# A causal convolution and two two-layer networks: the first tile's main convolution as fp32 diagonal products on TensorE

**Profile.** The page is one execution under the profiler, slowest core; times in us unless marked ns, Lnnn a source line. Parts: engine busy times, 40 slices in busy tenths (PEclk is TensorE's granted clock), DMA queues, the critical chain, the costliest instruction groups (busy, mean ns, idle before and its releaser), DMA issues.

```text
span 2235.5 us, 52659 instructions
## 1 busy us (share of the span) xinstructions
PE 2218.7 (99%) x19504; PEld 2086.1 (93%) x19504; DVE 1812.3 (81%) x2945; ACT 1446.2 (65%) x2547; POOL 0.7 (0%) x5
## 2 busy tenths in 40 slices
PE   7999999999999999999999999999999999999999
PEld 6999999999999999999999999999999999999998
DVE  8978888788887788887888878888778887788876
ACT  5766666666666666666666666666666666666665
POOL 0000000000000000000000000000000000000000
PEclk9999999999999999999999999999999999999999
DMA  3111000110001101101101011010110010110100
GB/s 111 53 34 33 16 26 24 33 33 16 26 24 33 33 18 29 28 24 33 33 14 28 24 33 33 16 26 24 33 33 16 26 30 27 33 27 20 28 17 25
DMA packets 37287, 65.54 MB, mean 29 GB/s; under 512 B 4496, under 2 KB 8592, under 8 KB 37264
## 3 DMA queue, kind: packets, MB, share of 16 engines
q1 hardware_dynamic: 37120, 65.23, 10.7%
q10 hardware_dynamic: 144, 0.01, 0.0%
HBM read 19.08 MB, written 12.58 MB: 14 GB/s over the span
## 4 chain that ended last, share of the span: by engine, by line
PE 98%; DVE 1%; DMA 0%; ACT 0%; issue 0%; SPq 0%; ACTq 0%; DVEq 0%
PE h_ps L228 40%; PE y_ps L228 27%; PE rest_ps L228 18%; PE h_ps L229 6%; PE y_ps L229 4%; PE rest_ps L229 3%; DMA inp<-inp 0%; DVE conv L522 0%; DVE g_lo L566 0%; DVE g L559 0%; ACT g_hi L362 0%; DVE conv_rest L522 0%; DMA tap_raw<-taps 0%; DVE wout L500 0%; SPq L184 0%
## 5 line engine op out<-in xcount | busy, mean ns | idle before, releaser
L228 PE MATMUL h_ps<-inp,win_hi 64*128 64x512 f32 x3072 | 1024.6, 387 | 8.8 <-DMA inp<-inp 5.9
L229 PE MATMUL h_ps<-inp,win_hi 64*128 64x512 f32 x3072 | 1024.6, 387 | 0.0
L362 ACT ACTIVATE g_hi<-g 128x512 fp32r<-128x512 f32 x1024 | 636.6, 633 | 339.4 <-DVE g L561 185.4
L228 PE MATMUL y_ps<-g_hi,wout 64*128 64x512 f32 x2048 | 790.6, 386 | 0.0
L229 PE MATMUL y_ps<-g_hi,wout 64*128 64x512 f32 x2048 | 790.6, 386 | 0.0
L354 ACT ACTIVATE act<-h_ps 128x512 f32<-128x512 f32 x1024 | 554.5, 593 | 354.4 <-PE h_ps L229 350.7
L566 DVE TENSOR_TENSOR g_lo<-g,g_hi 128x512 fp32r<-128x512 f32 x1024 | 687.4, 691 | 107.3 <-ACT g_hi L362 64.8
L228 PEld LDWEIGHTS h_ps<-inp,win_hi 64*128 64x128 f32 x3072 | 566.4, 184 | 51.0 <-issue 7.6
L228 PE MATMUL h_ps<-inp,win_lo 64*128 64x512 f32 x1536 | 594.0, 387 | 0.1
L229 PE MATMUL h_ps<-inp,win_lo 64*128 64x512 f32 x1536 | 594.0, 387 | 0.0
L229 PEld LDWEIGHTS h_ps<-inp,win_hi 64*128 64x128 f32 x3072 | 566.4, 184 | 0.2
(11 more groups left out here) (50 smaller groups left out, 2255.5 us busy)
## 6 DMA issues: line engine op xcount, KB each, us to landing
inp<-inp SPq DMA_DIRECT2D x128, 256.0 KB, 3.5
x_raw<-x_tiles SPq DMA_DIRECT2D x32, 259.0 KB, 3.2
out_tiles<-y SPq DMA_DIRECT2D x32, 256.0 KB, 2.0
x_raw_rest<-x_rest SPq DMA_DIRECT2D x32, 131.0 KB, 3.1
out_tiles<-y_rest SPq DMA_DIRECT2D x32, 128.0 KB, 2.3
stage_in<-w_in_a SPq DMA_DIRECT2D x4, 384.0 KB, 4.2
stage_out<-w_out_a SPq DMA_DIRECT2D x4, 384.0 KB, 4.1
stage_in<-w_in_b SPq DMA_DIRECT2D x4, 384.0 KB, 3.9
```

What stands on the lines that cost most here:

```text
L228: nc.tensor.matmul(banks[0][:, :], left[0], right[0], start=start, stop=stop)
L229: return nc.tensor.matmul(banks[1][:, :], left[1], right[1], start=start, stop=stop)
L362: nc.scalar.activation(g_hi[:, c % RING, :], g[:, c % RING, :], ACT.Copy).then_inc(g_hi_ready, 1)
```

**Timings so far.**

| what | value |
|---|---|
| median of 3 runs | 2237.92 us (2237.91 to 2237.93) |
| the profiled execution | 2237.39 us, span 2235.5 us |
| TensorE busy | 2218.7 us (99%) |
| VectorE busy | 1812.3 us (81%) |
| ScalarE busy | 1446.2 us (65%) |
| TensorE busy and granted clock from 10 to 15 us | 2.65 of 5 us, 0.68 |
| the same from 15 to 20 us | 4.22 of 5 us, 0.64 |
| the same from 40 to 50 us | 9.37 of 10 us, 1.00 |
| the same from 50 to 60 us | 6.65 of 10 us, 0.83 |
| the same from 60 to 80 us | 20.00 of 20 us, 1.00 |

**Task.**

```python
w = np.exp(weight - weight.max(-1, keepdims=True)); w = w / (w.sum(-1, keepdims=True) + 1e-9)
out = np.einsum('hk,bskhg->bshg', w, x_unf)       # 8 heads of 24 features, 7 taps
x = out.reshape(B * S, D)                         # 16384 x 192
h = x @ moe_w_in;  x = np.maximum(h, 0) ** 2 @ moe_w_out
h = x @ moe2_w_in; x = np.maximum(0.01 * h, h) @ moe2_w_out
```

**Change tried.** Only the start and the phase of A on tile 0 change, together with the order of some work in the phase of A on tile 1.

- TensorE makes the main convolution of tile 0: seven plain fp32 products of a diagonal 128 x 128 matrix with the shifted input, summed in `rest_ps[0]`. The diagonals are written by ScalarE from an identity (made by GpSimd) and the unnormalized exponentials; the division by their sum goes into the scale of the split that follows. The warm-up shrinks from 24 to 6 pairs of zero products.
- VectorE makes only the rest convolution of tile 0, also unnormalized.
- Unit 1 of tile 0 is written by ScalarE (HI) and VectorE (LO) across the partition halves; the DMA across is gone for this tile.
- TensorE's first six groups of products take unit 2 first, then 0, then 1.
- VectorE convolves the main part of tile 1 first, and then the rest; its split follows one pair earlier. The first `up` of a tile waits for each unit by itself, and on tile 1 takes the units in the order 0, 1, 2. In the first phase of A, and the one that follows, `down` of the last two pairs comes before `up` of the next phase.
- Loads and splits of weights are moved by some places; the first `x_rest` load is issued by ScalarE's queue.

```diff
-WARM_UP = 24
+WARM_UP = 6
...
@@ sync
-            copy_across(A, 0)
             next_x(1)
...
@@ tensor
             def up(m, p, n, tile, first=False, last=False):
...
-                if p == 0:
-                    pe.wait_ge(in_hi_ready[m], tile + 1)
...
-                    pe.wait_ge(copied[m], 32 * tile + 32)
+                second = m == A and isinstance(tile, int) and tile == 1
                 pe.wait_ge(h_emptied, n - 2)
-                for k, unit in enumerate((0, 2, 1)):
+                for k, unit in enumerate((0, 1, 2) if second else (0, 2, 1)):
+                    if p == 0 and unit == 0:
+                        pe.wait_ge(in_hi_ready[m], tile + 1)
+                        pe.wait_ge(in_lo_ready[m], tile + 1)
+                    if p == 0 and unit == 1:
+                        pe.wait_ge(copied[m], 32 * tile + (32 if m == B else 0))
+                    if p == 0 and unit == 2:
+                        pe.wait_ge(in_rest_hi_ready[m], rest_steps(m, tile))
+                        pe.wait_ge(in_rest_lo_ready[m], rest_steps(m, tile))
...
                 pe.wait_ge(win_hi_ready, 1)
+                pe.wait_ge(in_rest_hi_ready[A], 4)
+                step(2, HI, HI, start=True)
+                pe.wait_ge(win_lo_ready, 2)
+                step(2, LO, HI)
+                pe.wait_ge(in_rest_lo_ready[A], 4)
+                step(2, HI, LO)
                 pe.wait_ge(in_hi_ready[A], 1)
-                step(0, HI, HI, start=True)
+                step(0, HI, HI)
+                step(0, LO, HI)
                 pe.wait_ge(in_lo_ready[A], 1)
                 step(0, HI, LO)
-                pe.wait_ge(win_lo_ready, 1)
-                step(0, LO, HI)
-                pe.wait_ge(copied[A], 32)
+                pe.wait_ge(in_across_ready, 2)
                 step(1, HI, HI)
-                step(1, HI, LO)
                 step(1, LO, HI)
-                pe.wait_ge(in_rest_hi_ready[A], REST_STEPS[A])
-                step(2, HI, HI)
-                step(2, LO, HI)
-                pe.wait_ge(in_rest_lo_ready[A], REST_STEPS[A])
-                for done in step(2, HI, LO, stop=True):
+                pe.wait_ge(in_across_lo_ready, 2)
+                for done in step(1, HI, LO, stop=True):
                     done.then_inc(h_ready, 2)
+            def first_conv():
+                pe.wait_ge(x_loaded, 16)
+                for k in range(TAPS):
+                    pe.wait_ge(diag_ready, k + 1)
+                    done = nc.tensor.matmul(rest_ps[0][:, :], diag[:, k, :], x_raw[:, k:k + TILE],
+                                            start=k == 0, stop=k == TAPS - 1)
+                done.then_inc(first_conv_done, 1)
...
-                    elif then:
+                    elif then and not first:
                         then(ahead - PAIRS, n0 + 2 * ahead)
                     down(m, p, n0 + 2 * p, e, first)
+                    if ahead >= PAIRS and first:
+                        then(ahead - PAIRS, n0 + 2 * ahead)
...
-            for _ in range(WARM_UP):
-                both(y_ps, halves(zeros[:, 0:P]), halves(zeros[:, :]), start=True, stop=True)
+            zero_products(WARM_UP)
+            first_conv()
             up_first()
...
@@ scalar
+            def diagonal(k):
+                nc.scalar.activation(diag[:, k, :], ident[:, :], ACT.Copy,
+                                     scale=tap_exp[:, 0, k:k + 1]).then_inc(diag_ready, 1)
+            def split_first_hi():
+                t = inp[buffer(A, 0)]
+                sc.wait_ge(first_conv_done, 1)
+                nc.scalar.activation(t[:, HI, 0, :], rest_ps[0][:, :], ACT.Copy,
+                                     scale=tap_inv[:, 0:1]).then_inc(in_hi_ready[A], 1)
+                sc.wait_ge(in_hi_ready[A], 1)
+                for to, of in ((LOW, HIGH), (HIGH, LOW)):
+                    nc.scalar.activation(t[to, HI, 1, :], t[of, HI, 0, :].bitcast(F32),
+                                         ACT.Copy).then_inc(in_across_ready, 1)
...
-            sc.wait_ge(tap_step, 3)
-            nc.scalar.activation(tap_exp[:, :, :], tap_less[:, :, :], ACT.Exp).then_inc(tap_step, 1)
+            sc.wait_ge(tap_max_ready, 1)
+            for k in range(2):
+                exponent(k)
+            sc.wait_ge(ident_step, 2)
+            sc.wait_ge(tap_exp_ready, 1)
+            for k in range(TAPS):
+                diagonal(k)
             split_in_hi(0)
-            split_hi(A, 0)
+            sc.wait_ge(tap_inv_step, 2)
+            split_first_rest_hi()
             split_out_hi(0)
             split_in_hi(1)
...
+            split_first_hi()
+            split_out_hi(1)
...
@@ vector
+            def split_first_main_lo():
+                ve.wait_ge(in_hi_ready[A], 1)
+                split_first_lo(slice(0, P), slice(0, P), 0, in_lo_ready[A])
+                for to, of in ((LOW, HIGH), (HIGH, LOW)):
+                    split_first_lo(to, of, 1, in_across_lo_ready)
...
-            softmax_taps()
+            ve.wait_ge(taps_loaded, 16)
+            nc.vector.reduce_max(tap_neg[:, :], tap_raw[:, :, :], AX_X, negate=True).then_inc(tap_max_ready, 1)
+            invert_sums()
             for k in range(TAPS):
-                conv_tap(0, k, 0)
-            for k in range(2):
                 conv_tap(1, k, 0)
-            split_main_lo(A, 0)
-            split_in_lo(0)
-            for k in range(2, TAPS):
-                conv_tap(1, k, 0)
-            split_rest_lo(A, 0)
+            split_first_in_lo(0)
+            split_first_in_lo(1)
+            split_first_rest_lo()
+            split_out_lo(0)
             split_in_lo(1)
-            side = convolve(1, [0, 1, 1, 2, 2, 2, 3, 3, 3, 4, 4, 4, 4, 4], TAP_ORDER)
...
+            split_first_main_lo()
+            main, rest = ([lambda part=part, k=k: conv_tap(part, k, 1) for k in range(TAPS)] for part in range(2))
+            phase(A, 0, {},
+                  {0: [lambda: split_out_lo(1), *main[0:1]],
+                   1: [lambda: split_in_lo(2), *main[1:2]],
+                   2: [lambda: split_out_lo(2), *main[2:4]],
+                   3: [lambda: split_in_lo(3), *main[4:7]],
+                   4: [lambda: split_out_lo(3), *rest[0:4], lambda: split_main_lo(A, 1)],
+                   5: [*rest[4:7], lambda: split_rest_lo(A, 1)]})
```

More of the change, by code:

```diff
@@ L77, in build @@
         tap_raw = sb("tap_raw", [P, 2, TAPS])
-        tap_max = sb("tap_max", [P, 2])
-        tap_less = sb("tap_less", [P, 2, TAPS])
+        tap_neg = sb("tap_neg", [P, 2])
         tap_exp = sb("tap_exp", [P, 2, TAPS])
@@ L84, in build @@
         tap_w = sb("tap_w", [P, 2, TAPS])
+        ident = sb("ident", [P, P])
+        diag = sb("diag", [P, TAPS, P])
         x_raw = sb("x_raw", [P, width])
@@ L112, in build @@
         x_loaded = sem("x_loaded")
+        x_rest_loaded = sem("x_rest_loaded")
         stage_in_loaded = [sem(f"stage_in_loaded{s}") for s in range(2)]
@@ L118, in build @@
         warm_zeros = sem("warm_zeros")
-        tap_step = sem("tap_step")
+        tap_max_ready = sem("tap_max_ready")
+        tap_exp_ready = sem("tap_exp_ready")
+        tap_inv_step = sem("tap_inv_step")
+        tap_w_ready = sem("tap_w_ready")
+        ident_step = sem("ident_step")
+        diag_ready = sem("diag_ready")
+        first_conv_done = sem("first_conv_done")
+        in_across_ready = sem("in_across_ready")
+        in_across_lo_ready = sem("in_across_lo_ready")
         conv_step = [sem(f"conv_step{k}") for k in range(2)]
@@ L143, in build, with rest_steps @@
         block = ctx.enter_context(nc.Block())
-        REST_STEPS = [4, 1]
+        def rest_steps(m, tile):
+            return 4 * tile + 4 if m == A else tile + 1
         def first_phase(n, c):
@@ L161, in load_x @@
                 sp.dma_start(x_raw[:, :], x[tile, :, :]).then_inc(x_loaded, 16)
-                sp.dma_start(x_raw_rest[:, :], x_rest[tile, :, :]).then_inc(x_loaded, 16)
+                if not (isinstance(tile, int) and tile == 0):
+                    sp.dma_start(x_raw_rest[:, :], x_rest[tile, :, :]).then_inc(x_loaded, 16)
             def load_in(q):
@@ L166, in load_in @@
                 if q >= 2:
-                    sp.wait_ge(win_lo_ready, q - 1)
+                    sp.wait_ge(win_lo_ready, q)
                 sp.dma_start(stage_in[s][:, :, :, :],
@@ L186, in next_x @@
             def next_x(tile):
-                for k in range(2):
-                    sp.wait_ge(conv_step[k], TAPS * tile)
+                if isinstance(tile, int) and tile == 1:
+                    sp.wait_ge(first_conv_done, 1)
+                else:
+                    sp.wait_ge(conv_step[0], TAPS * (tile - 1))
+                sp.wait_ge(conv_step[1], TAPS * tile)
                 load_x(tile)
@@ L202, in _ @@
                 load_out(q)
-            copy_across(A, 0)
             next_x(1)
-            for q in range(2, QUARTERS):
-                load_in(q)
-                load_out(q)
+            load_in(2)
+            load_in(3)
```

(178 more changed lines are left out.)

**Predicted.** The prediction took TensorE to bound the kernel from about 60 us on, leaving only earlier waits to win. Its terms, 4.2 + 1.0 - 0.3 = 4.9 us gained, gave 2233.0 us, in a range of 2229.5 to 2236.0 us.

**After the run.** The kernel now needs 2.9% more time.

The changed kernel takes 2301.99 us (2301.8 to 2302.56) against 2237.93 us: a ratio of 1.0289 (95% interval 1.0276 to 1.0301), 64 us slower. The forecast was 2233.0 us.

A forecast was written before the change was run, and what follows sets the result against it.

The forecast's parts named there:

- TensorE is the limit from about 60 us on, and so only its waits in the first 60 us count: Whole kernel: TensorE sets the time from about 60 us on, so only its waits in the first 60 us can be won.
- the sum: Total of the start's terms: 4.2 + 1.0 - 0.3 = 4.9 us gained, giving 2233.0 us.
- the rival for slower: Start: diagonal products at lower clock end near 18 us, `h` at 22 us; 2 plus 3 us lost, 2243 us; slower 0.03.
- The fp32 products hide, up to about 7 us of them: Start: seven fp32 products, 1.6 to 13 us, hide up to about 7 us behind ScalarE and VectorE work until about 12 us.
- The first `h` at 15.7 us, 4.2 us sooner, and the first `down` at 18.5 to 19 us: Start: first `h` at 15.7 instead of 19.9 us, gaining 4.2 us; `down` at 18.5 to 19 us, first output weights split beforehand.
- VectorE ends the first phase near 52.5 us: First phase: VectorE sets the pace, ending near 52.5 instead of 57.5 us by starting 4.2 us earlier with 1 us of splits done.
- TensorE idles some 4 us around 44 to 49 us, and its clock may fall, which gives 1 to 2 us back: `down` of pair 6 waits for VectorE behind tile 1's rest split; some 4 us idle, 1 to 2 us lost if the clock falls.

**Why the prediction was wrong.**

**The main cause.** The change made the kernel 64 us slower because its two new tensors, `ident` and `diag`, shifted TensorE's moving operands (the input tiles and `g`, which stream through it) against its stationary ones (the weights) by 4032 bytes in SBUF, which is no multiple of 256. Every pair of row-half products then took 232.8 instead of 226.1 ns, through the whole program. With 64 unused bytes more, a shift of 4096 bytes, the same changed program took 2237.7 us. A shift of 128 bytes alone brought the kernel before to 2292.8 us, and shifting the weights along brought it back to 2238.0 us.

**TensorE is the limit from about 60 us on, and so only its waits in the first 60 us count.** This is the step that failed. For what could be won no run contradicts it, but it was used for the losses as well: the sum, its range and the rival for slower had only terms of the start, as if work that isn't edited could not change its price. TensorE's busy share of 100% from 60 us on said the opposite, that a few nanoseconds per product there weigh more than any wait: 6.7 ns times 9728 pairs are 65 us, and all the waits before 60 us are some 11 us of idle time. The lines that allocate `ident` and `diag` ahead of the input tiles were taken as storage and not as a change to every later operand's place.

**The fp32 products hide, up to about 7 us of them.** They took 7.34 us from 4.37 us on, and the first group of `up` began right behind them at 11.6 us. The main split came at 11.9 us; about 12 us had been forecast. This held: the chain of waits to the first `h` runs through VectorE and not through these products. Their length itself was a guess, anything from 1.6 to 13 us.

**The first `h` at 15.7 us, 4.2 us sooner, and the first `down` at 18.5 to 19 us.** Right in direction, too early in size: the first activation began at 16.85 us in place of 19.92 us, 3.1 us sooner, and the first `down` at 20.3 us in place of 24.2 us. The forecast had VectorE done with its rest convolution and its splits at about 12 us. It split weights until 14.0 us and only then came to the remainders of the main part, three operations that ended at 16.25 us. That chain starts with the load of the rest input, which landed at 4.35 us. In the changed kernel with 64 bytes more the load landed at 5.14 us, and the first activation came at 17.64 us, 0.8 us later as well.

**VectorE ends the first phase near 52.5 us.** Timeline of VectorE in the changed kernel:

```profile
44.78 1.52 DVE L644 SCALAR_TENSOR_TENSOR conv_rest<-x_raw_rest,tap_w,conv_rest 128x256 f32<-128x256 f32 x3
48.09 1.77 DVE L662 TENSOR_TENSOR inp<-conv_rest,inp 64x256 fp32r<-64x256 f32 x4 [1.80 <-ACT inp L414]
...
53.88 1.30 DVE L688 TENSOR_TENSOR g_lo<-g,g_hi 128x512 fp32r<-128x512 f32 x2
59.76 1.29 DVE L681 TENSOR_TENSOR g<-act 128x512 f32<-128x512 f32 x2 [4.59 <-ACT act L391]
```

It ended at 55.2 us, 2.3 us before the 57.5 us of the kernel before and not 5. Of the 3.1 us that it had gained at the first `h`, about 1 us went into the wait for ScalarE's split of tile 1's rest, 1.80 us in place of 0.85 us. Behind the phase it idled for 4.6 us, since `up` of the next tile, which feeds it, now stands behind `down` of pair 6.

**TensorE idles some 4 us around 44 to 49 us, and its clock may fall, which gives 1 to 2 us back.** The wait came: 4.7 us, until 51.4 us. TensorE's timeline and the busy times by stretch of the changed kernel:

```profile
51.40 0.76 PE L245 MATMUL rest_ps<-g_hi,wout 64*128 64x512 f32 x1 [4.73 <-ACT g_hi L399]
...
66.24 0.47 PE L245 MATMUL rest_ps<-g_hi,wout 64*128 64x512 f32 x1 [0.61 <-ACT g_hi L399]
```
```profile
50.00:55.00 5.00, 3.60 (x16) 2.69 (x18) 4.82 (x8) 3.44 (x6) 0.00 (x0) 0.59 0.14 57
55.00:60.00 5.00, 5.00 (x34) 3.89 (x34) 0.41 (x2) 0.87 (x2) 0.00 (x0) 0.72 0.02 3
```

The same stretches, and the first `down` of tile 1, in the kernel before:

```profile
50.00:55.00 5.00, 1.65 (x8) 1.48 (x10) 4.81 (x10) 2.46 (x5) 0.00 (x0) 0.77 0.96 267
55.00:60.00 5.00, 5.00 (x40) 4.49 (x40) 4.42 (x7) 3.75 (x8) 0.00 (x0) 0.88 0.39 154
```
```profile
65.45 0.39 PE L228 MATMUL rest_ps<-g_hi,wout 64*128 64x512 f32 x1
```

Behind the idle time the granted clock is 0.59 and 0.72, so in part at the lower level of 1.2 GHz, where products come 0.42 us apart instead of 0.23 us. The kernel before had 0.77 and 0.88 in the same stretches, after its own idle time of 3.5 us. What was mis-sized is what goes back: not 1 to 2 us, of which the sum took off only 0.3 us, but all of it. The changed kernel begins the first `down` 3.9 us ahead and, at 66.24 us, the first `down` of tile 1 some 0.8 us behind the kernel before (65.45 us). With 64 bytes more the same two points are these:

```profile
21.01 0.39 PE L246 MATMUL rest_ps<-g_hi,wout 64*128 64x512 f32 x1
...
66.23 0.47 PE L246 MATMUL rest_ps<-g_hi,wout 64*128 64x512 f32 x1 [0.67 <-ACT g_hi L400]
```

That is 3.2 us ahead and 0.8 us behind, and the median is that of before (ratio 0.9998). The same products between the two points took 45.2 us there in place of 41.2 us: TensorE idled for 6.7 us in place of 4.0 us, and was busy 1.3 us longer. So the start's part of the sum was nil and not 4.9 us. That the place of `down` before `up`, behind VectorE's split of tile 1's rest, costs this is read from the traces and not shown: no run put the order back alone.

**The way to slower that was named** (diagonal products at the lower clock, 2243 us) did not happen: the granted clock was 1.00 from 5 to 15 us, and the products were done at 11.7 us and not near 18 us. The slowdown that came had no rival of its own.

**What stays open.** The runs show that the distance of moving operands from weights decides, with a fast case at multiples of 256 bytes (0, 256 and 4096 were run), but not by what. A cost of each matmul by its own operand is out, since moving `g` alone by 64 bytes slowed the products on the input tiles too (0.229 us). Nor does the remainder by 256 fix the price: with `g` alone moved by 64 bytes the kernel took 2270.6 us, with `g` and the input tiles moved by 64 bytes 2259.9 us. In the first case the distance between `g` and the input tiles changed too, and no run tells the two apart. How far the two row halves lag behind each other differs between the kernels (PEld is busy between 161 and 189 of 200 us) without following the time. With the input tiles and all behind them moved by 64 bytes three executions took 2257 to 2260 us and one 2302.9 us; that one left no trace, and whether one distance can have two prices is not shown. The Trainium skill, "SBUF — State Buffer", section "A bandwidth-pool intuition that's wrong (but worth ruling out)", gives TensorE a second, independent read port for weights and counts contention as a lock or a starved generator only; by that, the two reads should not hinder each other wherever they lie. Here a shift of 128 bytes between them cost 55 us, and the measurement decides.

**What to carry to other kernels.**

When a change adds or removes an SBUF tensor, look at where it puts the operands of the engine that is busy 99% of the time, and compare the instructions per stretch in a part that wasn't edited before reading any wait: 1718 against 1769 matmuls in 200 us told more than the whole start. Pad so that moving operands move against the weights by a multiple of 256 bytes (256 and 4096 were fast here), or put new tensors behind the hot operands (which no run here tried). In this kernel the padding was worth 64 us, while the change itself was worth nothing (2237.7 against 2238.0 us): by the traces, the 3 us won at the first `down` went into more idle time and more products at the lower clock before 66 us.

**What the runs showed of the hardware.**

- Row-half fp32r products of 64x512 took 226.1 to 226.2 ns a pair at a granted clock of 1.00 with moving operands and weights at the old distance or a multiple of 256 bytes from it (256 and 4096 were run), and 228.6, 232.0 and 232.8 ns at remainders of 64, 128 and 192.
- A plain fp32 product of 128x128 by 512 columns leaves two matmul records; behind the first ones its weight loads come 0.43 us apart, so one product takes 0.86 us, 3.8 times a pair of fp32r products:

```profile
8.11 0.19 PEld L309 LDWEIGHTS rest_ps<-x_raw,diag 128*128 128x128 f32 x1 [0.24 <-issue]
8.54 0.19 PEld L309 LDWEIGHTS rest_ps<-x_raw,diag 128*128 128x128 f32 x1 [0.24 <-issue]
8.97 0.19 PEld L309 LDWEIGHTS rest_ps<-x_raw,diag 128*128 128x128 f32 x1 [0.24 <-issue]
```

The Trainium skill, "FP8 and Floating Point Precision", section "TensorE Precision Notes", has true fp32 as four passes through the array; the trace is near it, with 3.8.
